# Seven Strassen products in the second feed-forward block of a fused attention kernel

## What was changed

The matrices w_a and w_b are put side by side for each chunk of 128 features and seen as a 2 x 2 block matrix: two halves of the inner dimension (256 each) by a and b. The tokens are seen as two halves as well, in two groups of tiles: 512 tokens as 2 x 256, and 640 tokens as 2 x 320. One unit of work is a chunk and a group, so there are 24 units. Each takes seven products with an inner dimension of 256 in place of eight. The sums of y (five per group) and of the weights (five per chunk) that Strassen's scheme needs are made on GpSimd and VectorE, and the sums, not the originals, are split into high and low parts. Weight sums sit in three slots and are made two units ahead. Some of the seven products collect in the same PSUM bank as others: ScalarE copies the bank to SBUF between two of them, GpSimd forms two differences, and VectorE mixes banks and copies in six steps, two of which are the multiplication of a by b. The products by w_o now run in groups of two chunks per tile of 128 tokens, and VectorE adds their results to an SBUF accumulator. The output of the first block is loaded and turned tile by tile, mostly before the second block starts.

```diff
-SPLIT_AT = B * WHOLE * P
-N2 = 384
-TILES2 = N2 // P
-PASSES2 = TOKENS // N2
+N_OF = (256, 320)
+COL_OF = (0, 2 * N_OF[0])
...
+GROUPS = FC2 // 2
+UNITS = [(0, 0), (1, 0), (2, 0), (0, 1), (1, 1), (2, 1), (3, 0), (3, 1)]
+UNITS += [(f, cb) for f in range(4, FC2 - 2) for cb in range(2)]
+UNITS += [(FC2 - 2, 0), (FC2 - 1, 0), (FC2 - 2, 1), (FC2 - 1, 1)]
+M_ORDER = (3, 2, 1, 5, 4, 6, 7)
+Q_SLOT = {1: 0, 3: 1, 4: 2, 6: 3, 7: 4, 2: 5, 5: 6}
+SUM_ORDER = ((2, 1, 5, 6, 7), (5, 2, 1, 6, 7))
+PART_ORDER = ((3, 2, 1, 5, 4, 6, 7), (3, 5, 2, 1, 4, 6, 7))
+RAWS, WOS, QS = 3, 4, 3
+Q_AT = {3: 3} | {2 * f - 4: f for f in range(4, FC2)}
+WO_AT = {4 * (f // 2) + 1 + f % 2: f for f in range(FC2)}
+O_AFTER = {3: [(0, 0), (0, 1)], 4: [(0, 2), (0, 3)], 5: [(0, 4), (0, 5)], 6: [(0, 6), (0, 7), (0, 8)]}
+for _g in range(1, GROUPS - 1):
+    O_AFTER |= {4 * _g + 3: [(_g, 0), (_g, 1)], 4 * _g + 4: [(_g, 2), (_g, 3), (_g, 4)],
+                4 * _g + 5: [(_g, 5), (_g, 6)], 4 * _g + 6: [(_g, 7), (_g, 8)]}
+O_AFTER[4 * GROUPS - 1] = [(GROUPS - 1, _t) for _t in range(TILES)]
+Y_RING = 2
...
+        def banks(u):
+
+            return {name: (4 * u + n) % 6 for n, name in enumerate("YZXW")}
...
+        def y_terms(cb, m):
+
+            y11, y12 = yT[cb][:, 0:2, half(cb, 0)], yT[cb][:, 2:4, half(cb, 0)]
+            y21, y22 = yT[cb][:, 0:2, half(cb, 1)], yT[cb][:, 2:4, half(cb, 1)]
+            return {1: (y11, y22, ALU.add), 2: (y21, y22, ALU.add), 5: (y11, y12, ALU.add),
+                    6: (y21, y11, ALU.subtract), 7: (y12, y22, ALU.subtract)}[m]
+
+        def w_pure(f, m):
+
+            raw = w_raw[f % RAWS]
+            return raw[:, 0, 0:2, :] if m == 2 else raw[:, 1, 2:4, :]
+
+        def w_terms(f, m):
+
+            raw = w_raw[f % RAWS]
+            w11, w21, w12, w22 = raw[:, 0, 0:2, :], raw[:, 0, 2:4, :], raw[:, 1, 0:2, :], raw[:, 1, 2:4, :]
+            return {1: (w11, w22, ALU.add), 3: (w12, w22, ALU.subtract), 4: (w21, w11, ALU.subtract),
+                    6: (w11, w12, ALU.add), 7: (w21, w22, ALU.add)}[m]
...
+            def sums_of_q(f):
+                pool.wait_ge(raw_in[f % RAWS], 16 * (f // RAWS + 1))
+                if f < 2:
+                    pool.wait_ge(down_done, LAST_SEQ - 1)
+                elif f < QS:
+                    pool.wait_ge(u_full, up_use(LAST_SEQ) + 1)
+                else:
+                    pool.wait_ge(product_done, 7 * unit_of(f - QS, 1) + 7)
+                for m in (1, 3, 4, 6, 7):
+                    one, two, sign = w_terms(f, m)
+                    last = nc.gpsimd.tensor_tensor(q_sum[f % QS][:, Q_SLOT[m], :, :], one, two, sign)
+                last.then_inc(q_summed, 1)
+
+            def differences(u):
+                n = N_OF[UNITS[u][1]]
+                s1, s2, s3 = (m_sb[:, u % 2, m, 0:n] for m in range(3))
+                pool.wait_ge(kept_out, 3 * u + 2)
+                nc.gpsimd.tensor_tensor(s3, s3, s2, ALU.subtract).then_inc(differed, 1)
+                pool.wait_ge(kept_out, 3 * u + 3)
+                pool.wait_ge(differed, 2 * u + 1)
+                nc.gpsimd.tensor_tensor(s1, s1, s3, ALU.add).then_inc(differed, 1)
+
+            def lo_of_g2(u):
+                f, cb = UNITS[u]
+                pool.wait_ge(g2hi_done, u + 1)
+                here = (slice(None), f // 2 % 2, f % 2, cols_of(u))
+                nc.gpsimd.tensor_tensor(g2_lo[here], g_f[:, u % 2, 0:2 * N_OF[cb]], g2_hi[here].bitcast(f32),
+                                        ALU.subtract).then_inc(g2lo_done, 1)
+
+            pool.wait_ge(yT_out, 4)
+            for m in SUM_ORDER[0]:
+                sum_of_y(m)
+            sums_of_q(0)
+            sums_of_q(1)
+            sums_of_q(2)
+            differences(0)
+            late_sum_of_y(6)
+            late_sum_of_y(7)
+            for u in range(1, len(UNITS)):
+                differences(u)
+                lo_of_g2(u - 1)
+                if u - 1 in Q_AT:
+                    sums_of_q(Q_AT[u - 1])
+            lo_of_g2(len(UNITS) - 1)
...
+            def hi_of_q(f):
+                act.wait_ge(q_summed, f + 1)
+                nc.scalar.activation(q_hi[f % QS][:, 0:5, :, :], q_sum[f % QS][:, 0:5, :, :], ACT.Copy)
+                nc.scalar.activation(q_hi[f % QS][:, 5, :, :], w_pure(f, 2), ACT.Copy)
+                nc.scalar.activation(q_hi[f % QS][:, 6, :, :], w_pure(f, 5), ACT.Copy).then_inc(qhi_done, 1)
+
+            def hi_of_wo(f):
+                hi, _, raw = wo[f % WOS]
+                act.wait_ge(wo_in[f % WOS], 16 * (f // WOS + 1))
+                nc.scalar.activation(hi[:, :], raw[:, :], ACT.Copy).then_inc(wohi_done, 1)
+
+            def keep_products(u):
+                n = N_OF[UNITS[u][1]]
+                for at, (name, place) in enumerate((("Y", 2), ("Z", 1), ("X", 0))):
+                    act.wait_ge(product_done, 7 * u + at + 1)
+                    if u >= 2:
+                        act.wait_ge(mixed, 6 * (u - 2) + 6)
+                        act.wait_ge(differed, 2 * (u - 2) + 2)
+                    nc.scalar.activation(m_sb[:, u % 2, place, 0:n], ps[:, banks(u)[name], 0:n],
+                                         ACT.Copy).then_inc(kept_out, 1)
+
+            def hi_of_g2(u):
+                f, cb = UNITS[u]
+                act.wait_ge(mixed, 6 * u + 6)
+                if f >= 4:
+                    act.wait_ge(o_full, TILES * (f // 2 - 1))
+                nc.scalar.activation(g2_hi[:, f // 2 % 2, f % 2, cols_of(u)], g_f[:, u % 2, 0:2 * N_OF[cb]],
+                                     ACT.Copy).then_inc(g2hi_done, 1)
...
+            def lo_of_q(f):
+                dve.wait_ge(qhi_done, f + 1)
+                nc.vector.tensor_tensor(q_lo[f % QS][:, 0:5, :, :], q_sum[f % QS][:, 0:5, :, :],
+                                        q_hi[f % QS][:, 0:5, :, :].bitcast(f32), ALU.subtract)
+                nc.vector.tensor_tensor(q_lo[f % QS][:, 5, :, :], w_pure(f, 2), q_hi[f % QS][:, 5, :, :].bitcast(f32),
+                                        ALU.subtract)
+                nc.vector.tensor_tensor(q_lo[f % QS][:, 6, :, :], w_pure(f, 5), q_hi[f % QS][:, 6, :, :].bitcast(f32),
+                                        ALU.subtract).then_inc(qlo_done, 1)
+
+            def lo_of_wo(f):
+                hi, lo, raw = wo[f % WOS]
+                dve.wait_ge(wohi_done, f + 1)
+                nc.vector.tensor_tensor(lo[:, :], raw[:, :], hi[:, :].bitcast(f32), ALU.subtract).then_inc(wolo_done, 1)
+
+            def mix(u):
+                n = N_OF[UNITS[u][1]]
+                bank = banks(u)
+                y_out, z_out, x_out, w_out_ = (ps[:, bank[name], 0:n] for name in "YZXW")
+                c11, c22 = m_sb[:, u % 2, 0, 0:n], m_sb[:, u % 2, 2, 0:n]
+                dve.wait_ge(product_done, 7 * u + 5)
+                dve.wait_ge(differed, 2 * u + 2)
+                nc.vector.tensor_tensor(c11, z_out, c11, ALU.add).then_inc(mixed, 1)
+                dve.wait_ge(mixed, 6 * u + 1)
+                nc.vector.tensor_tensor(c11, c11, y_out, ALU.subtract).then_inc(mixed, 1)
+                dve.wait_ge(product_done, 7 * u + 6)
+                nc.vector.tensor_tensor(c22, x_out, c22, ALU.add).then_inc(mixed, 1)
+                dve.wait_ge(mixed, 6 * u + 3)
+                if u >= 2:
+                    dve.wait_ge(g2lo_done, u - 1)
+                nc.vector.tensor_tensor(g_f[:, u % 2, n:2 * n], z_out, c22, ALU.mult).then_inc(mixed, 1)
+                dve.wait_ge(product_done, 7 * u + 7)
+                nc.vector.tensor_tensor(c11, w_out_, c11, ALU.add).then_inc(mixed, 1)
+                dve.wait_ge(mixed, 6 * u + 5)
+                nc.vector.tensor_tensor(g_f[:, u % 2, 0:n], y_out, c11, ALU.mult).then_inc(mixed, 1)
+
+            def add_out(g, t):
+                n = O_ORDER.index((g, t))
+                dve.wait_ge(o_full, n + 1)
+                if g == 0:
+                    dve.wait_ge(ylo_done[1], 7)
+                    nc.vector.tensor_copy(o_sb[:, t, :], ps[:, GT + n % 2, :]).then_inc(o_added, 1)
+                else:
+                    dve.wait_ge(o_added, TILES * (g - 1) + t + 1)
+                    nc.vector.tensor_tensor(o_sb[:, t, :], ps[:, GT + n % 2, :], o_sb[:, t, :], ALU.add)\
+                      .then_inc(o_added, 1)
...
+            lo_of_y(0, 6)
+            lo_of_y(0, 7)
+            lo_of_q(0)
+            lo_of_g(LAST_SEQ)
+            lo_of_q(1)
+            lo_of_y(1, 3)
+            sum_of_y(5)
+            lo_of_q(2)
+            lo_of_y(1, 5)
+            mix(0)
+            sum_of_y(2)
+            sum_of_y(1)
+            lo_of_wo(0)
+            lo_of_y(1, 2)
+            lo_of_y(1, 1)
+            mix(1)
+            lo_of_y(1, 4)
+            lo_of_y(1, 6)
+            lo_of_wo(1)
+            lo_of_y(1, 7)
+            for u in range(2, len(UNITS)):
+                mix(u)
+                if u - 1 in Q_AT:
+                    lo_of_q(Q_AT[u - 1])
+                if u in WO_AT and WO_AT[u] >= 2:
+                    lo_of_wo(WO_AT[u])
```

(184 more changed lines are left out.)

327 lines of the change are left out of this document (158 added, 169 removed).

## The computation

```python
def _attn_ref(q, k, v):                       # q, k, v: [2, 8, 576, 64]
    scores = scale * np.matmul(q, k.transpose(0, 1, 3, 2))
    kth = np.partition(scores, -top_k, axis=-1)[..., -top_k:-top_k + 1]   # top_k = 32
    scores = np.where(scores >= kth, scores, -1000000000.0)
    attn = softmax(scores)
    return np.matmul(attn, v)

def _moe_ref(x, w_in, w_out, alpha):          # x: [1152, 512], w_in: [512, 2048]
    h = x @ w_in
    g = np.maximum(h, 0.0) + alpha * np.minimum(h, 0.0)
    return g @ w_out

def _moe2_ref(x, w_a, w_b, w_out):            # w_a, w_b: [512, 1536], w_out: [1536, 512]
    a = x @ w_a
    b = x @ w_b
    return a * b @ w_out
```

## Where the time went without the edit

| what | value |
|---|---|
| median of 3 runs | 643.55 us (643.09 to 643.65) |
| the profiled execution | 644.02 us, its span in the trace 642.2 us |
| TensorE busy | 610.9 us (95%) |
| VectorE busy | 424.3 us (66%) |
| ScalarE busy | 350.6 us (55%) |
| GpSimd busy | 186.7 us (29%), none after 400 us |
| products of y with w_a and w_b | 3 lines of 288, 384 columns each |

### Its profile

How to read it: one execution, slowest core, us unless ns; L and a number is a source line. 1 busy time by engine, 2 the same in 40 slices (tenths; PEclk the granted TensorE clock), 3 DMA queues, 4 the chain that set the end, 5 groups by cost and what they waited for, 6 DMA issues and landing times.

```text
span 642.2 us, 10825 instructions
## 1 busy us (share of the span) xinstructions
PE 610.9 (95%) x4188; PEld 508.6 (79%) x4188; DVE 424.3 (66%) x848; ACT 350.6 (55%) x630; POOL 186.7 (29%) x209
## 2 busy tenths in 40 slices
PE   8787699999999999998998999999999999999998
PEld 6564476677788778887777878899999999999997
DVE  6999999999999999999999006664322122212111
ACT  3899776687887777777667544543322112121112
POOL 0036244438687554544545460000000000000000
PEclk9897889999999999999999999999999999999999
DMA  8999572342223422332330442720011000010001
GB/s 284 355 397 374 189 256 60 100 127 72 82 59 115 140 64 61 101 109 95 112 99 21 142 141 83 293 100 1 1 50 50 0 1 1 0 50 1 1 1 49
DMA packets 30930, 68.06 MB, mean 106 GB/s; under 512 B 2720, under 2 KB 7328, under 8 KB 30752
## 3 DMA queue, kind: packets, MB, share of 16 engines
q1 hardware_dynamic: 30736, 67.32, 31.3%
q10 hardware_dynamic: 144, 0.07, 0.0%
HBM read 53.22 MB, written 14.16 MB: 105 GB/s over the span
## 4 chain that ended last, share of the span: by engine, by line
DVE 52%; PE 44%; issue 3%; POOL 1%; ACT 0%
DVE top L828 26%; DVE work L836 24%; PE ps L1212 8%; PE ps L1210 8%; PE ps L1211 8%; PE ps L1224 4%; PE ps L1225 4%; PE ps L1223 4%; PE ps L1081 1%; PE ps L1042 1%; PE ps L1044 1%; PE ps L1083 1%; PE ps L1043 1%; PE ps L1082 1%; DVE top L852 1%
## 5 line engine op out<-in xcount | busy, mean ns | idle before, releaser
L828 DVE MAX8 top<-work 128x8 f32<-128x576 f32 x210 | 149.4, 759 | 0.0
L925 DVE TENSOR_TENSOR ab<-ps,a_sb 128x384 f32<-128x384 f32 x36 | 20.1, 557 | 134.3 <-PE ps L1212 134.3
L836 DVE MATCH_REPLACE8 work<-top,work 128x576 f32<-128x576 f32 x140 | 103.7, 754 | 0.0
L1210 PE MATMUL ps<-y_parts,wab 128*128 128x384 f32 x288 | 97.2, 338 | 0.0
L1212 PE MATMUL ps<-y_parts,wab 128*128 128x384 f32 x288 | 96.6, 336 | 0.0
L1211 PE MATMUL ps<-y_parts,wab 128*128 128x384 f32 x288 | 96.4, 335 | 0.0
L582 ACT ACTIVATE p_sb<-s_sb,ends 128x576 f32<-128x576 f32 x72 | 55.2, 778 | 25.3 <-POOL span L457 25.2
L1042 PE MATMUL ps<-win_hi,xT_parts 128*128 128x512 f32 x144 | 60.6, 421 | 5.7 <-issue 3.2
L797 ACT ACTIVATE ab_hi<-ab 128x384 fp32r<-128x384 f32 x36 | 18.9, 525 | 78.0 <-DVE ab L925 78.0
L793 ACT ACTIVATE a_sb<-ps 128x384 f32<-128x384 f32 x36 | 17.7, 491 | 78.8 <-PE ps L1212 78.8
L1044 PE MATMUL ps<-win_hi,xT_parts 128*128 128x512 f32 x144 | 57.6, 400 | 0.0
(11 more groups left out here) (107 smaller groups left out, 1365.0 us busy)
## 6 DMA issues: line engine op xcount, KB each, us to landing
v_sb<-in_v SPq DMA_DIRECT2D x36, 320.0 KB, 2.9
s_dram<-keep_sb SPq DMA_DIRECT2D x16, 576.0 KB, 6.0
s_sb<-s_dram SPq DMA_DIRECT2D x16, 576.0 KB, 3.9
k_sb<-in_kT SPq DMA_DIRECT2D x23, 288.0 KB, 3.1
win_raw<-in_w_in SPq DMA_DIRECT2D x4, 1024.0 KB, 8.4
wout_raw<-in_w_out SPq DMA_DIRECT2D x4, 1024.0 KB, 8.9
wab_raw<-in_w_a SPq DMA_DIRECT2D x8, 384.0 KB, 3.9
wab_raw<-in_w_b SPq DMA_DIRECT2D x8, 384.0 KB, 6.1
```

The source lines that it names most:

```text
L828: largest = nc.vector.max(top32[:, pair.par, c, 8 * r:8 * r + 8], work[:, c, :] if r else s_sb[:, pair.slot, c, :])
L836: nc.vector.match_replace(work[:, c, :], top32[:, pair.par, c, 8 * r:8 * r + 8], work[:, c, :] if r else s_sb[:, pair.slot, c, :], -3.0e38)\
L1210: nc.tensor.matmul(ps[:, bank, 0:N2], hi, y_hi[:, k, :], start=(k == 0), stop=False)
```

## Forecast, written ahead of the run

TensorE was taken to set the second block's pace. From 643.5 us, 18.7 for fewer product columns came off, 8 of stalls were added and 1.5 at the end came off: 631.3 us, range 624 to 645.

## Measured

Change in run time: +3.1%.

The changed kernel takes 663.35 us (median of 4 runs, 663.32 to 664.36), against 643.55 us before (643.09 to 643.65): ratio 1.0312, 95% interval 1.0299 to 1.0325. It is 3.1% slower. The profiled execution took 664.36 us, its span is 662.4 us.

The account below looks back on a forecast made before the run.

Parts of the forecast that it names:

- 18.7 us less, all on the path: Second block's TensorE products: 331,776 columns become 290,304, 150.2 us becomes 131.5, all of it saved time.
- In the steady part all three fit and their chains lie two units ahead: Second block, per chunk: VectorE 11.7, ScalarE 6.6, GpSimd 9.1 us fit within TensorE's 17.2 us.
- scattered stalls: Second block after its start: 2 us of TensorE stalls charged.
- 6 us of stalls there and at the end of the first block: Start of second block and end of first: VectorE has some 21 us of work against 14.6 of products; 6 us charged.
- 1.5 us back: End of the kernel: the nine last output products overlap their split, where 3.2 us were idle before; 1.5 us less.
- The rival: Second block: 24 units each wait 1.2 us for copy, difference or mix, plus 8 us: 652 us; slower 0.14.
- the 8 us of the forecast: Stalls charged: 6 us at the second block's start and the first block's end, 2 us scattered later.

Follow-up runs that it names:

- Three other orders: Kernel with both orders, start reordered: mixes before third weight set 642.37 us; GpSimd's differences first as well 642.34 us; instead ScalarE's copies before everything else 640.6 us.
- the two slowest: Kernel with both orders, first unit's copies and mixes before the third weight set: 642.37 us; GpSimd's differences before that set's sums as well: 642.34 us.
- both orders: Changed kernel with first block's last split first, additions first, weight sets split one unit after their sums, last chunk's set a unit earlier: 639.78 us.
- the run whose first unit waited 3.4 us up to 421 us: Kernel with both orders, first unit's ScalarE copies and VectorE mixes put before the third weight set: 642.37 us.

## Review

### Why the prediction was wrong

The prediction was 631 us, faster with a chance of 0.82; measured were 663.35 us. The direction failed. The main cause is the order of work in three lines. Each set of combined weights passed from GpSimd to ScalarE to VectorE within one unit, ScalarE and VectorE stood waiting for it (50.0 and 32.0 us between 450 and 640 us), and the copies and additions that TensorE needed next stood behind it. With VectorE's additions put ahead of the weight set, the kernel took 650.83 us, 12.5 us less; with the splitting of a set moved one unit behind its sums as well, 645.45 us, 17.9 us less; no work was removed in either.

- **"18.7 us less, all on the path": nearly right.** The count of columns was right, and so was the assumption that weight loads hide. The rate is a little worse at small widths: 0.147 us for 320 columns and 0.121 us for 256, in place of 0.145 and 0.116. 504 x 0.147 + 504 x 0.121 = 135 us, not 131.5, so the saving is about 15 us. The sum left out that the turning of 20 pieces of y (128x128), 1.7 us, moves out of the second block; it comes back in the start.
- **"In the steady part all three fit and their chains lie two units ahead": the step that failed.** The sums of busy time were right: VectorE is busy 60% of 450 to 640 us, ScalarE 28%, GpSimd 50%. But work that is due two units later, put ahead of work that is due now in a line that runs in order, passes its wait on. The prediction compared loads and did not follow the lines. It charged 2 us for scattered stalls; TensorE stood idle for 16.1 us from 450 to 640 us (1.0 before). Counted as distances between the starts of two products above the rate of their width, it lost 24.3 us from 450 us to its last product, against 2.5 before; that holds the idle time, the slow products after each gap and a stretch at the lower clock (0.76 from 600 to 607 us). Order alone gave back 20.2 us: the kernel took 659.93 us with only the first block's last split put first, and 639.78 us with the additions and the weight sets reordered as well.
- **"6 us of stalls there and at the end of the first block": too small.** The second block began 8.4 us later than before, 1.7 us of it by the turning that moved there. 3.7 us were a wait of the first block's last products for a split that stood behind the first weight set on VectorE; with the split first the kernel took 659.93 us, 3.4 us less. Then the first units, up to 450 us, lost 7.5 us in gaps and slow products. The granted clock fell in both parts (0.81 from 411 to 420 us, 0.94 from 420 to 450 us), which is at most 0.19 x 9 + 0.06 x 30 = 3.5 us of these two numbers. Together about 16 us. One part was missed in kind: VectorE's 512-column subtractions with two SBUF inputs take 1.22 us in place of 0.68 beside GpSimd, and all such operations together 12.4 us more between 385 and 445 us. How much of that reached TensorE stays open. The prices were taken from rows in which GpSimd was idle or the input was in PSUM.
- **"1.5 us back" at the end: not so.** The idle time of the last stretch before was the end of the work behind TensorE's last product (3.2 us), and that is 3.2 us after the change too.
- **The rival came nearest, and its sum was wrong.** It said that every unit waits about a microsecond, "because each engine runs in order and GpSimd slows VectorE beside it", and ends at 652 us; all of "slower" had a chance of 0.14. It was right on the lines in order, but it looked for waits on ScalarE's copy, GpSimd's difference or VectorE's mix, and 12.5 of TensorE's 15.7 us of waits between 450 and 640 us were for VectorE's additions of the w_o results. Its own terms do not give 652 us either: 24 x 1.2 + 8 us of stalls in place of the 8 us of the forecast are 631.3 - 8 + 36.8 = 660 us, 3 us from the measurement. That it comes so near is in part luck, since the lost time lay elsewhere.

From the forecast to the measurement: 631.3 + 3.5 (rate) - 1.7 (turning moved) + 20 (22 in place of 2 in the steady part) + 9.5 (15.5 in place of 6 at the start) + 1.5 (end) = 664 us, against 663.35 us. The terms for the start and for the steady part are read from distances between starts, less what the kernel before lost there, and each is good to some 2 us.

The gain was there, though smaller than forecast. With the orders mended (the first block's last split, the additions and the weight sets) and nothing else changed, the kernel took 639.78 us against 643.54 us before (ratio 0.9943, interval 0.9928 to 0.9958). About 8.5 us of forecast saving stay lost: 3.5 by the rate, and most of the rest at the start, where the second block begins 3.5 us later than before the change and then loses 8.7 us up to 450 us, against 6 us charged. There VectorE is busy 98% of 410 to 440 us. Three other orders gave 640.6 to 642.4 us, which shows that none of them is better and not that none exists; in the two slowest VectorE itself waited 4 to 5 us of those 30. With the weight sums of the first three chunks left out, and their parts taken from the weights as loaded, it was 3.8 us less. How much of those 3.8 us is the shared port and how much is GpSimd's own time stays open: the runs with spare GpSimd work (642.95 us with sums, 645.15 us with fills), meant to part the two, hardly met VectorE's splits.

### What to carry to other kernels

Before counting on an engine's idle share, write down its line in order and ask of each entry when its input is ready and when its output is due: work that is prepared ahead belongs behind work that is due now, and each hand-off of it belongs in a later step than the one before it. If a reordering only moves a wait from one unit to the next while some engine is busy 98% of the stretch, try to take load off it: here three more orders gave nothing, and leaving out sums gave 3.8 us. Price an operation with two SBUF inputs as it runs beside GpSimd if GpSimd gets work in the same stretch.

### What the runs showed of the hardware

- VectorE subtractions of 512 columns from SBUF took 0.68 us alone and 1.22 us with GpSimd at work throughout; 256 columns took 0.42 us alone, about 0.95 us beside GpSimd operations of 0.7 us and 1.10 us beside one of 0.88 us. The same split of w_o took 0.68 us alone and 1.36 us beside GpSimd in one kernel (both orders). Operations with one input in PSUM kept their time (0.42 us for 256 columns, 0.49 us for 320).
- f32r products with a weight load each ran at 0.121 us for 256 columns, 0.147 us for 320, 0.174 us for 384 and 0.228 to 0.231 us for 512, that is 0.47 ns a column at 256 and 0.45 at 512: no floor of the weight load appears down to 256 columns.
- After the longest waits of TensorE a stretch at the lower clock followed: 0.81 of full for 411 to 420 us in the changed kernel (3.7 us of wait), 0.68 for 420 to 430 us in the run whose first unit waited 3.4 us up to 421 us, and 0.66 for 430 to 440 us where a wait of 4.2 us ended at 434 us. The length of the wait alone did not decide it: two waits of 1.93 us in the changed kernel were followed by 1.00 (560 to 567 us) and by 0.76 (600 to 607 us).
